# ScalarE's first copy ahead of an operand's conversion, and VectorE's operand work behind the sums, in the second layer's first steps

## The edit

The copy of P1 is put ahead of the conversions of the next pair's operands on ScalarE in every step. On VectorE the low half of operand B21 moves from the end of step 0 to step 1, behind the combinations and ahead of the sums of step 0; in step 1 the difference T1 comes after the first four sums and ahead of the hidden tiles' low halves. One warm-up matmul is added at the program's start.

```diff
--- before.py
+++ after.py
@@ -51,7 +51,7 @@
 VW = D + 1
 VMAX = L_TILES * 2 * VW
 FIRST = 2 * LQ
-WARM_UP = 8
+WARM_UP = 9
 MASK_L = 0
 EYE = 6 * P
 MASK_S = EYE + P
@@ -987,12 +987,11 @@
             late_operands = {0: (1,), 7: (5, 6)}
             for n in range(STEPS2):
                 pair, part = divmod(n, PARTS2)
+                act.wait_ge(product_done, PRODUCTS * n + P1)
+                nc.scalar.activation(p1_sb[:, :], up_ps[0][:, 0:TB], ACT.Copy).then_inc(p1_copied, 1)
                 if pair + 1 < PAIRS:
                     for e in early_operands.get(part, ()):
                         high_operand(pair + 1, e)
-                act.wait_ge(product_done, PRODUCTS * n + P1)
-                nc.scalar.activation(p1_sb[:, :], up_ps[0][:, 0:TB], ACT.Copy).then_inc(p1_copied, 1)
-                if pair + 1 < PAIRS:
                     for e in late_operands.get(part, ()):
                         high_operand(pair + 1, e)
                 if n + 1 < STEPS2:
@@ -1264,15 +1263,19 @@
                     add_tiles(KC * (CHUNKS1 - 1), NBLK - 1, range(KC), LATE_BANKS, LAST)
                     for i in range(4):
                         low_hidden(n, i)
+                elif n == 1:
+                    low_operand(1, B21)
+                    for i in range(4):
+                        add_bank(n - 1, 0, i)
                     next_operand(last_ops)
+                    for i in range(4):
+                        low_hidden(n, i)
+                    for i in range(4):
+                        add_bank(n - 1, 1, i)
                 else:
                     for i in range(4):
                         add_bank(n - 1, 0, i)
-                        if n > 1:
-                            low_hidden(n, i)
-                    for i in range(4):
-                        if n == 1:
-                            low_hidden(n, i)
+                        low_hidden(n, i)
                     for i in range(4):
                         add_bank(n - 1, 1, i)
                         if i == 2:
```

## The program it belongs to

```python
def _moe2_ref(x, w_in, w_out) -> np.ndarray:      # x 2304x512, w_in 512x2048, w_out 2048x512
    h = x @ w_in
    r = np.maximum(h, 0.0)
    g = r * r
    return (g @ w_out).astype(np.float32)
```

## The kernel as it stood

| what | value |
|---|---|
| median of 3 runs | 951.38 us (950.34 to 952.76) |
| the profiled execution's own time | 952.83 us |
| its span in the profile | 950.7 us |
| TensorE busy | 938.6 us (99%) |
| VectorE busy | 637.8 us (67%) |
| ScalarE busy | 469.7 us (49%) |
| GpSimd busy | 495.8 us (52%) |
| granted clock of TensorE | full in all 40 slices |
| stretch 577.20 to 586.78 us (step 1's up products), length | 9.58 us |
| stretch 627.10 to 642.70 us (one later step: 90 matmuls), length | 15.60 us |

### Profiler output for the unedited kernel

How to read it: one execution, slowest core, us unless ns; L and a number is a source line. 1 busy time by engine, 2 the same in 40 slices (tenths; PEclk the granted TensorE clock), 3 DMA queues, 4 the chain that set the end, 5 groups by cost and what they waited for, 6 DMA issues and landing times.

```text
span 950.7 us, 15274 instructions
## 1 busy us (share of the span) xinstructions
PE 938.6 (99%) x5240; PEld 851.0 (90%) x5240; DVE 637.8 (67%) x1155; ACT 469.7 (49%) x898; POOL 495.8 (52%) x402
## 2 busy tenths in 40 slices
PE   8989999999999999999999999999999999999998
PEld 7878888887888888878888888999999999999998
DVE  6876666857668655776865558775687665655555
ACT  4653345434444433543333238565766656565642
POOL 2444344635545455362322358867576866666551
PEclk9999999999999999999999999999999999999999
DMA  7621332243332222232122222213133222242211
GB/s 219 206 80 60 109 116 91 81 133 100 107 105 83 98 100 98 69 100 59 53 66 66 66 67 68 79 54 88 47 88 122 77 60 74 66 134 67 66 45 66
DMA packets 44688, 83.96 MB, mean 88 GB/s; under 512 B 5088, under 2 KB 7008, under 8 KB 44640
## 3 DMA queue, kind: packets, MB, share of 16 engines
q1 hardware_dynamic: 44128, 82.90, 28.9%
q10 hardware_dynamic: 512, 0.48, 0.2%
HBM read 78.64 MB, written 4.72 MB: 88 GB/s over the span
## 4 chain that ended last, share of the span: by engine, by line
PE 90%; DVE 4%; DMA 2%; issue 1%; SPq 1%; POOL 1%; ACT 1%; ACTq 0%; POOLq 0%; DVEq 0%
PE bank L628 81%; PE bank L543 3%; PE bank L567 3%; PE bank L555 1%; DMA raw_w<-weights 1%; PE bank L540 1%; PE bank L578 1%; DVE acc L1135 1%; POOL w_lo L410 1%; DMA k_sb<-kT 1%; DVE acc L1061 0%; DVE w_lo L1238 0%; PE bank L590 0%; DVE x_lo L1067 0%; PE bank L597 0%
## 5 line engine op out<-in xcount | busy, mean ns | idle before, releaser
L410 POOL TENSOR_TENSOR w_lo<-raw_w,w_hi 128x512 fp32r<-128x512 f32 x168 | 217.7, 1316 | 299.4 <-ACT w_hi L865 299.4
L628 PE MATMUL bank<-x_hi,w_hi 128*128 128x384 f32 (+3 forms) x816 | 293.2, 359 | 1.8 <-DVE u_sb L1223 1.3
L628 PE MATMUL bank<-x_hi,w_lo 128*128 128x384 f32 (+3 forms) x816 | 289.3, 355 | 0.0
L628 PE MATMUL bank<-x_lo,w_hi 128*128 128x384 f32 (+3 forms) x816 | 289.0, 354 | 0.0
L628 PEld LDWEIGHTS bank<-x_hi,w_hi 128*128 128x128 f32 x816 | 153.7, 188 | 17.5 <-DVE u_sb L1223 1.6
L628 PEld LDWEIGHTS bank<-x_hi,w_lo 128*128 128x128 f32 x816 | 153.6, 188 | 15.7
L628 PEld LDWEIGHTS bank<-x_lo,w_hi 128*128 128x128 f32 x816 | 153.8, 188 | 13.7
L1135 DVE TENSOR_TENSOR acc<-bank,acc 128x512 f32<-128x512 f32 (+1 forms) x220 | 131.0, 631 | 51.3 <-PE bank L628 51.2
L628 PE MATMUL bank<-w_hi,w2o_lo 128*128 128x384 f32 x384 | 128.3, 334 | 0.0
L628 PE MATMUL bank<-w_hi,w2o_hi 128*128 128x384 f32 x384 | 128.3, 334 | 0.0
L628 PE MATMUL bank<-w_lo,w2o_hi 128*128 128x384 f32 x384 | 128.3, 334 | 0.0
(11 more groups left out here) (80 smaller groups left out, 1384.8 us busy)
## 6 DMA issues: line engine op xcount, KB each, us to landing
raw_w<-weights SPq DMA_DIRECT2D x240, 256.0 KB, 2.8
q_sb<-qT SPq DMA_DIRECT2D x15, 288.0 KB, 3.1
k_sb<-kT SPq DMA_DIRECT2D x30, 144.0 KB, 4.2
v_sb<-v_local SPq DMA_DIRECT2D x8, 390.0 KB, 5.3
out<-acc SPq DMA_DIRECT2D x2, 1536.0 KB, 6.9
v_sb<-v_strided SPq DMA_DIRECT2D x8, 325.0 KB, 4.5
out<-acc SPq DMA_DIRECT2D x2, 384.0 KB, 2.5
out<-acc SPq DMA_DIRECT2D x4, 192.0 KB, 1.9
```

The lines of the kernel that those rows point to most:

```text
L410: nc.gpsimd.tensor_tensor(lo, raw_w[:, i, :], hi.bitcast(F32), ALU.subtract).then_inc(w_split[i], 1)
L628: mm = nc.tensor.matmul(ps[:, 0:width], w[:, col:col + P], x, start=(first and p == 0), stop=(last and p == 2), skip_group_check=True)
```

## Timing with the edit

The kernel needs nearly the same time, 0.23% less.

The changed kernel takes 949.26 us (median of 20 runs, 947.65 to 951.7) beside 951.51 us (20 runs, 949.69 to 953.21) for the kernel before: ratio 0.9977, 95% interval 0.9970 to 0.9985, a gain of 2.25 us or 0.23%, with an interval from 1.4 to 2.9 us. The profiled span is 946.6 us beside 950.7 us.

The account below looks back on a forecast made before the run. The prediction took TensorE, busy 99% of the span, as the bound; about 1.4 us from step 1 and 0.7 us from step 2 sum to 2.1 us, giving 949.3 us, range 947.7 to 951.0.

Parts of the forecast that it names:

- a sum of 2.1 us: Whole predicted gain in the second layer's steps 1 and 2: about 1.4 us plus 0.7 us.
- 1.4 in step 1: Second layer, step 1: without B21's low half ahead, U2 starts 1.41 us earlier; the last product's end moves about 1.4 us.
- 0.7 in step 2: Second layer, step 2: TensorE's 0.77 us wait for ScalarE's copy of the first product goes, counted as 0.7 us.
- some 0.35 us of wait ahead of the product P4: Step 1: the part of TensorE's 1.58 us wait for U2 expected to stay, some 0.35 us.
- about 0.25 us ahead of P3: Step 1: wait expected to stay ahead of the last product, about 0.25 us; before, TensorE waited 0.36 us for C22.
- TensorE stays the limit to the end: Behind step 2 TensorE was to stay the limit, so nothing should eat the gain.
- The feared margin: VectorE's moved work leaves about 1 us before U2 of step 2; a 2 to 3 us stretch would give 951.5 us.
- the waits of 0.35 us in step 1 and 0.77 us in step 2: TensorE's waits for ScalarE's copy of the first product, both claimed to go once the copy precedes the conversions.

## Looking back

### Why the prediction was right

**The main cause.** In the kernel before VectorE made the low half of operand B21 (1.49 us) directly ahead of the sum U2 that TensorE waited for in the second layer's step 1. With that one instruction moved behind the step's combinations, and nothing else changed, step 1's stretch of TensorE (its up products) fell from 9.58 to 8.18 us and the stretch from there to step 3's start from 24.68 to 23.93 us: 2.15 us together. The kernel took 949.37 us beside 951.28 (ratio 0.9978, 0.9969 to 0.9988). The whole change took 2.16 us out of the same stretches and measured 0.9977.

**The size was right.** The prediction was 949.3 us from a sum of 2.1 us: 1.4 in step 1 and 0.7 in step 2. The trace shows 1.40 (9.58 to 8.18 us) and 0.76 (24.68 to 23.92 us), and the median is 949.26 us. That the median lies within 0.04 us of the forecast is luck, as the interval of the ratio is 1.4 us wide; that the two stretches came out is not. Step 1 came out by its steps: U2 had been held for 1.41 us by the conversion ahead of it, and what stays of the wait is VectorE's low halves of the hidden tiles, four in 4.65 us. The prediction expected some 0.35 us of wait ahead of the product P4 and about 0.25 us ahead of P3; they are 0.51 and 0.36 us of idle weight loading. The first of these was undersized by its own rows: the idle time began at 584.25 - 1.58 = 582.67 us, so TensorE, 0.35 us sooner, comes there at 582.32 and not at 582.5 us, while U2 (0.55 us from 582.24) ends at 582.79 and not at 582.85 us. Neither number stands in the sum, which takes step 1's gain from U2's earlier start.

**Nothing behind it gave the gain back.** The prediction argued that TensorE stays the limit to the end. From step 3's start to the end both programs take 339.2 us.

**The feared margin held.** The prediction put VectorE about 1 us ahead of TensorE at U2 of step 2. Four low halves of step 1 took 4.69 us beside GpSimd, the sums ended at 595.74 us and U2 at 596.20 us; TensorE, which started step 2 at 591.81 us, needed U2 five products (5.20 us) later at 597.01 us. So 0.8 us was left. With the difference for operand T1 moved alone the same queue did come late, by 0.27 us at the sum C22.

**The step that it had wrong: whose the gain in step 2 is.** The prediction took the copy of P1, held behind ScalarE's conversions of 0.83 and 0.85 us, as the cause of the waits of 0.35 us in step 1 and 0.77 us in step 2. For step 1 it still counted only U2's earlier start, and rightly so: with the copy's move alone step 1 stayed at 9.57 us, as TensorE's wait for U2 grew from 1.58 to 1.90 us while the one for the copy went. For step 2 it gave 0.7 us to the copy's move. Alone that move does bring it (24.68 to 23.92 us, and 951.12 us in all beside 951.28), but in this change it isn't needed: with the moves on VectorE alone and ScalarE's order as before, both stretches were as short (8.17 and 23.92 us, 949.7 us in all). The copy's move is worth 0.76 us in step 2 only while T1's difference on VectorE is late; once VectorE is earlier, the copy ends in time in the old order too. The gains of the parts alone, 0.77 us for the copy, 2.15 for B21 and 0.51 for T1's difference, sum to 3.4 us where the whole gives 2.16.

**One chain that it did not see.** The prediction laid step 2's wait to the order on ScalarE, and an expectation written later held that the wait would come back with T1's difference at its old place. It did not: with only B21 moved the copy ended 3.46 us behind step 2's start instead of 4.73, and 4.16 was soon enough. VectorE's low halves took 3.05 instead of 4.15 us. They had a start of 1.30 us on GpSimd's subtractions instead of 0.47 us, and a lone instruction of 0.55 us takes up to 1.65 us beside those; that this is the reason is read from the traces and was not tested by a run of its own. The copy was held in the first place because it stood in line: in the kernel before ScalarE sat idle for 6.07 us ahead of a conversion, while the copy behind it, which ran at 599.36 us, had its product about 3 us earlier (in the changed kernel the copy starts 1.24 us behind the step's first matmul, which would be 596.34 us here). The Trainium skill, page "PSUM — Partial Sum Buffer", section "Engine vs sequencer instructions", says that ScalarE's and VectorE's queues are strictly first in, first out; the trace agrees.

**The ninth warm-up matmul** was taken to fill a wait and stands at nothing in the sum. Alone it left both stretches as they were and measured 951.1 us beside 951.15 (0.9984 to 1.0005). In the two profiles of before and after it sped up the first scores (1.67 to 1.03 us), and the next transfer's wait grew from 0.39 to 1.56 us. But 23 of 114 timed executions with eight warm-up matmuls had a mean granted clock of 0.996 or less, and none of 32 with nine. So a share of the gain of a few tenths of a microsecond is likely, and its size stays open.

### What to carry to other kernels

On an engine off the critical path look for the one instruction that stands directly ahead of what the busy engine waits for, and ask whether it is needed yet; here 1.49 us of work for the next pair of token halves held TensorE for 1.4 us. When several waits stand in a row, a wait removed ahead of a longer one only moves into it: price the last of them, and test each edit alone, as edits that mend the same wait do not add up. For a gain of a few tenths of a per cent, measure the stretch in the trace from one instruction to another beside the total time.

### What was not expected of the hardware

Executions of unchanged code differed more than the change brought: eight profiles reached step 1 between 574.83 and 577.20 us, and the four latest had waits for VectorE in the first layer of up to 1.1 and 1.5 us that the four others lacked. The same 128x384 subtraction on VectorE took 0.55 us alone and up to 1.65 us beside GpSimd's, and four in a row took 3.05, 4.15, 4.69 or 5.24 us, the longer the less of a start they had on GpSimd's (1.30, 0.47, 0.42 us, and 0.39 us behind it).

TensorE's clock can fall back at the start. In one profile with eight warm-up matmuls the granted clock was full for the first four scores (1.03 us), and half from 8 to 10 us, behind a wait of 1.16 us; the four scores there took 1.91 us. With nine, TensorE waited 1.56 us at the same place and the clock stayed full.
